# Four input splits made during the last attention pair, and the last down tiles' second parts on VectorE

### What does this kernel compute?

```python
# q, k, v: (4, 8, 576, 64), s: (4, 8, 576); x: (2304, 512); d_ff = 1536
def _attn_ref(q, k, v, s):
    scores = scale * np.matmul(q, k.transpose(0, 1, 3, 2))
    s_pos = np.maximum(s, 0.0)
    cum = np.cumsum(s_pos, axis=-1)
    bias = -(cum[:, :, :, None] - cum[:, :, None, :])
    scores = np.where(causal, -1000000000.0, scores + np.minimum(bias, 0.0))
    scores = scores - np.max(scores, axis=-1, keepdims=True)
    attn = np.exp(scores)
    attn = attn / (np.sum(attn, axis=-1, keepdims=True) + 1e-09)
    return np.matmul(attn, v)

def _moe_ref(x, w_gate, w_val, w_out, rms_g):
    rms = np.sqrt(np.mean(x * x, axis=-1, keepdims=True) + 1e-06)
    xn = x / rms * rms_g
    g = xn @ w_gate
    silu = g * (1.0 / (1.0 + np.exp(-g)))
    return silu * (xn @ w_val) @ w_out

def _moe2_ref(x, w_gate, w_val, w_out):      # the same without the norm
    ...

def reference(...):
    attn_out = _attn_ref(...)
    x = attn_out.transpose(0, 2, 1, 3).reshape(B * S, H * D)
    return _moe2_ref(_moe_ref(x, ...), ...)
```

### What does the change do?

Splits `XW` 0 to 3 of the third block are put into the attention after the square sum of pair 14, seven steps apart: ScalarE makes the first parts of B11, B22, T1 and B21, and VectorE the second parts of B11, B22 and T1 and the differences T1, T3 and T2. `b_sp` is laid out by blocks, and the attention's buffers are reordered, so that the first four blocks lie on buffers of the even pairs. The pieces of the norm stand 5 steps apart and not 9. In the down projection of phase 3, steps `XW` 4 to 7 and the weight blocks are spread anew, and the second parts of the down weight tiles 2 to 11 are made by VectorE and not by GpSimd, counted by a semaphore of their own. The indexing of `b_sp` in the matmul of the products is changed accordingly.

```diff
@@ -61,7 +61,7 @@
     PRODUCTS = {"P1": ("A11", "B11"), "P2": ("A12", "B21"), "P3": ("S4", "B22"), "P4": ("A22", "T4"),
                 "P5": ("S1", "T1"), "P6": ("S2", "T2"), "P7": ("S3", "T3")}
     A_PLACE = {x: n for n, x in enumerate(("A11", "A12", "S1", "A22", "S2", "S3", "S4"))}
-    B_PLACE = {x: n for n, x in enumerate(("B11", "B21", "B22", "T1", "T2", "T3", "T4"))}
+    B_PLACE = {x: n for n, x in enumerate(("B11", "B22", "T1", "B21", "T2", "T3", "T4"))}
 
     HALF_ROWS = ((0, 0), (0, 1), (1, 0), (1, 1), (1, 2), (1, 3), (0, 2), (0, 3))
 
...
@@ -134,7 +134,7 @@
         xn = [("XN", t, h, c) for h, c in HALF_ROWS]
         if t == STAGE1:
             weights = [[(x, t * MLPS, n, 0)] for x, n in (("WA", 0), ("WS", 0), ("WB", 0), ("WA", 1), ("WS", 1))]
-            return [[], xw[0], xw[1] + weights[0], xw[2] + weights[1], xw[3], xw[4] + weights[2], xw[5], xw[6], xw[7]] + weights[3:]
+            return [[], weights[0], xw[4] + weights[1], xw[5], xw[6] + weights[2], xw[7]] + weights[3:]
         return [[("R", t, 0, 0), ("R", t, 1, 0)], [("RV", t, 0, 0)], [("RV", t, 1, 0)], xn[:4], xn[4:]] + xw
 
     def winograd(ph):
...
@@ -238,7 +238,8 @@
 
     RING = ("T", "Q", "PV0", "PV1", "R2")
 
-    NORM_APART, RV_PARTS = 9, 4
+    NORM_APART, RV_PARTS = 5, 4
+    EARLY_BLOCKS, XW_APART = 4, 7
     att = list(attention_order())
     first = att.index(("SQ", BATCH_PAIRS - 1, 0, 0)) + 1
     order, rest = att[:first], att[first:]
...
@@ -265,6 +266,10 @@
             for x in norm:
                 at += NORM_APART
                 now.insert(at, x)
+
+            at = now.index(("SQ", PAIRS - 2, 0, 0)) + 1
+            for n in range(EARLY_BLOCKS):
+                now.insert(at + n * XW_APART, ("XW", STAGE1, n, 0))
         order += weave(mlp, now, ("D", t * MLPS + 1, 1, 0))
     assert not rest
 
...
@@ -413,14 +418,17 @@
 
         one = ExitStack()
         with one:
-            cum_bc = [sb(one, f"cum_bc{i}", [P, 2, FULL * P]) for i in range(2)]
-            cum_tail = sb(one, "cum_tail", [P, S])
+
             q_raw = [sb(one, f"q_raw{i}", [P, TILES, 2, D]) for i in range(2)]
             k_raw = [sb(one, f"k_raw{i}", [P, TILES, 2, D]) for i in range(2)]
-            v_f = [sb(one, f"v_f{i}", [P, 2, TILES, D]) for i in range(2)]
+            v_f, cum_bc, k_t, q_t = [], [], [], []
+            for i in range(2):
+                v_f.append(sb(one, f"v_f{i}", [P, 2, TILES, D]))
+                cum_bc.append(sb(one, f"cum_bc{i}", [P, 2, FULL * P]))
+                k_t.append(sb(one, f"k_t{i}", [P, 2, S], F32R))
+                q_t.append(sb(one, f"q_t{i}", [P, 2, FULL * P], F32R))
+            cum_tail = sb(one, "cum_tail", [P, S])
             pt_f = sb(one, "pt_f", [P, 2, PT_LEN])
-            k_t = [sb(one, f"k_t{i}", [P, 2, S], F32R) for i in range(2)]
-            q_t = [sb(one, f"q_t{i}", [P, 2, FULL * P], F32R) for i in range(2)]
             q_tail = [sb(one, f"q_tail{i}", [P, 2, P], F32R) for i in range(2)]
             probs = [sb(one, f"probs{i}", [P, P_LEN]) for i in range(SLOTS)]
             neg_max_all = sb(one, "neg_max", [P, SLOTS, 2])
...
@@ -443,7 +451,8 @@
         two = ExitStack()
         with two:
 
-            b_sp = sb(two, "b_sp", [P, 2, 7, 2, W], F32R)
+
+            b_sp = sb(two, "b_sp", [P, 7, 2, 2, W], F32R)
             a_sp = [sb(two, f"a_sp{i}", [P, 2, len(A_PLACE), 2, P], F32R) for i in range(GV_RING)]
             raw.append(sb(two, "raw3", [P, 2, KT, P]))
             s2 = sb(two, "s2", [P, 2, P])
...
@@ -642,7 +652,7 @@
             return bass.AP(base.tensor, base.offset, [base.ap[0], [XCOLS, 2], [step, 2], [1, W // 2]])
 
         def b_block(name, part):
-            return b_sp[:, part, B_PLACE[name], :, :].rearrange("p k (a w) -> p k a w", a=2)
+            return b_sp[:, B_PLACE[name], part, :, :].rearrange("p k (a w) -> p k a w", a=2)
 
         def y_block(ph, name):
 
...
@@ -764,6 +774,17 @@
             else:
                 eng.wait_ge(y_copied, y0[before] + bank + 1)
 
+
+
+        WO_DVE = range((STAGE1 * MLPS - 1) * FT + 2, STAGE1 * MLPS * FT)
+
+        def wo_split(n, eng):
+
+            if n in WO_DVE:
+                eng.wait_ge(wo_lo_dve_done, n - WO_DVE.start + 1)
+            else:
+                eng.wait_ge(wo_lo_done, n + 1 - (len(WO_DVE) if n >= WO_DVE.stop else 0))
+
         def down_read(n, eng):
 
             ph, f = divmod(n, FT)
...
@@ -822,7 +843,7 @@
                     elif kind == "gv":
                         sp.wait_ge(gv_lo_done, n + 1)
                     else:
-                        sp.wait_ge(wo_lo_done, n + 2)
+                        wo_split(n + 1, sp)
                     load_raw(k)
 
             sp.dma_start(s_in, sf).then_inc(s_loaded, 16)
...
@@ -999,7 +1020,7 @@
                                                 ALU.subtract).then_inc(wb_lo_done, 1)
                 elif kind == "WO":
                     wo_lo(a * FT + b)
-                elif kind == "D":
+                elif kind == "D" and a * FT + b + 2 not in WO_DVE:
                     wo_lo(a * FT + b + 2)
 
         @block.vector
...
@@ -1147,8 +1168,14 @@
                         u_lo(a, b - 1)
                 elif kind == "D" and winograd(a):
                     u_lo(a, b + 2)
-                elif kind == "D" and b == 0:
-                    u_lo(a, FT - 1)
+                elif kind == "D":
+                    if b == 0:
+                        u_lo(a, FT - 1)
+                    n = a * FT + b + 2
+                    if n in WO_DVE:
+                        dve.wait_ge(wo_hi_done, n + 1)
+                        nc.vector.tensor_tensor(wo_sp[n % WO_RING][:, LO, :], raw_tiles("wo", n),
+                                                wo_sp[n % WO_RING][:, HI, :].bitcast(FP32), ALU.subtract).then_inc(wo_lo_dve_done, 1)
                 elif kind == "US":
                     u_lo(a, b)
                 elif kind == "RV2":
...
@@ -1389,7 +1416,11 @@
                             act.wait_ge(p_ready["P3"], step2(ph, 0))
                             act.wait_ge(blocks_done, (ph - STAGE1 * MLPS) * 7)
                         else:
-                            act.wait_ge(ring_done, RINGS)
+                            act.wait_ge(ring_ready, max(ring_use["Q", PAIRS - 1, 2, 0], ring_use["PV0", PAIRS - 2, 0, 0]) + 1)
+                            act.wait_ge(s_ready, unit(PAIRS - 2, 0) + 1)
+                            act.wait_ge(z_done, 2 * (unit(PAIRS - 2, 0) + 1))
+                    if a == STAGE1 and b == EARLY_BLOCKS:
+                        act.wait_ge(ring_done, RINGS)
                     for name in {0: ("B11",), 1: ("B22",), 2: ("T1",), 3: ("B21",), 4: ("T2",), 5: ("T3",), 6: ("T4",)}.get(b, ()):
                         split_hi(ph, name)
                 elif kind == "Y":
...
@@ -1705,7 +1736,7 @@
                 elif kind == "DL":
                     if b == 0:
                         pe.wait_ge(u_lo_done, (a + 1) * FT)
-                        pe.wait_ge(wo_lo_done, (a + 1) * FT)
+                        wo_split((a + 1) * FT - 1, pe)
                     for f in range(FT - LAST_F, FT):
                         mm = down(a, f, b, False, f == FT - 1)
                     mm.then_inc(acc_ready, 1)
```

More of the change, by code:

```diff
@@ L541, in attention_moe_program @@
         wo_lo_done = sem("wo_lo_done")
+        wo_lo_dve_done = sem("wo_lo_dve_done")
         gate_ready = sem("gate_ready")
@@ L1686, in _ @@
                         mm = nc.tensor.matmul(psum[:, bank, 0:W], a_sp[n % GV_RING][:, w, A_PLACE[a_name], kt, :],
-                                              b_sp[:, x, B_PLACE[b_name], kt, :], start=fresh and m == 0, stop=m == len(todo) - 1,
+                                              b_sp[:, B_PLACE[b_name], x, kt, :], start=fresh and m == 0, stop=m == len(todo) - 1,
                                               skip_group_check=not fresh)
@@ L1692, in _ @@
                         pe.wait_ge(u_lo_done, a * FT + b + 1)
-                        pe.wait_ge(wo_lo_done, a * FT + b + 1)
+                        wo_split(a * FT + b, pe)
                     for acc in down_accs(kind, a):
```

### Where does the old version spend its time?

The page is one execution under the profiler, slowest core; times in us unless marked ns, Lnnn a source line. Parts: engine busy times, 40 slices in busy tenths (PEclk is TensorE's granted clock), DMA queues, the critical chain, the costliest instruction groups (busy, mean ns, idle before and its releaser), DMA issues.

```text
span 1108.9 us, 19209 instructions
## 1 busy us (share of the span) xinstructions
PE 1069.8 (96%) x6152; PEld 956.4 (86%) x6152; DVE 692.3 (62%) x1331; ACT 615.2 (55%) x1316; POOL 708.0 (64%) x758
## 2 busy tenths in 40 slices
PE   7988999999999999997899999999999999999998
PEld 3656998997888887885799999999779999999986
DVE  5666642455355535676588745887877875488742
ACT  3776563655466657664455544556545655366532
POOL 2674575756566864677688682786836878258731
PEclk9988999999999999999999999999999999999999
DMA  5753554444545552422322231123231223112211
GB/s 136 182 138 94 142 146 126 108 126 128 167 125 138 139 147 76 117 70 85 108 72 66 90 95 39 49 67 95 86 104 39 77 77 95 57 40 77 77 39 57
DMA packets 183619, 108.07 MB, mean 97 GB/s; under 512 B 64800, under 2 KB 163104, under 8 KB 183520
## 3 DMA queue, kind: packets, MB, share of 16 engines
q1 hardware_dynamic: 182304, 106.55, 33.9%
q10 hardware_dynamic: 1216, 0.30, 0.1%
HBM read 102.02 MB, written 4.79 MB: 96 GB/s over the span
## 4 chain that ended last, share of the span: by engine, by line
PE 45%; DVE 5%; issue 2%; POOL 1%; ACT 1%; DMA 1%; SPq 0%; DVEq 0%; ACTq 0%; POOLq 0%
PE psum L1686 30%; PE psum L1516 15%; DVE x_t L1168 1%; DVE u_sp L1031 1%; DVE x_t L1054 0%; DVE sq_sum L1113 0%; DVE a_sp L1215 0%; DVE b_sp L1039 0%; PE psum L1646 0%; DMA out<-u_gate_val 0%; POOL a_sp L998 0%; DMA raw<-in_moe_w_val 0%; DVE u_gate_val L1244 0%; POOL s L985 0%; ACT wo_sp L1295 0%
## 5 line engine op out<-in xcount | busy, mean ns | idle before, releaser
L1686 PE MATMUL psum<-b_sp,a_sp 128*128 128x384 f32 x2016 | 353.2, 335 | 2.7 <-ACT p L1432 1.3
L1686 PEld LDWEIGHTS psum<-b_sp,a_sp 128*128 128x128 f32 x2016 | 348.8, 188 | 6.6 <-issue 3.9
L1646 PE MATMUL psum<-xs,gv_sp 128*128 128x384 f32 x1152 | 235.4, 347 | 0.1
L911 POOL TENSOR_TENSOR wo_sp<-raw,wo_sp 128x512 fp32r<-128x512 f32 x96 | 135.0, 1410 | 113.1 <-ACT wo_sp L1295 113.0
L1646 PEld LDWEIGHTS psum<-xs,gv_sp 128*128 128x128 f32 x1152 | 194.9, 188 | 10.3 <-issue 5.8
L1516 PE MATMUL psum<-wo_sp,u_sp 128*128 128x512 f32 x648 | 157.8, 402 | 11.2 <-POOL wo_sp L911 10.4
L904 POOL TENSOR_TENSOR gv_sp<-raw,gv_sp 128x1024 fp32r<-128x1024 f32 x48 | 116.1, 2419 | 72.5 <-ACT gv_sp L1288 72.3
L1516 PE MATMUL psum<-u_sp,wo_sp 128*128 128x384 f32 x864 | 161.0, 341 | 0.3 <-POOL wo_sp L911 0.3
L1516 PEld LDWEIGHTS psum<-wo_sp,u_sp 128*128 128x128 f32 x648 | 122.5, 191 | 44.1 <-issue 13.9
L1516 PEld LDWEIGHTS psum<-u_sp,wo_sp 128*128 128x128 f32 x864 | 150.4, 188 | 3.2 <-issue 2.7
L1031 DVE TENSOR_TENSOR u_sp<-u_raw,u_sp 128x384 fp32r<-128x384 f32 (+1 forms) x96 | 106.7, 1111 | 63.2 <-ACT u_sp L1305 62.4
(11 more groups left out here) (121 smaller groups left out, 1469.4 us busy)
## 6 DMA issues: line engine op xcount, KB each, us to landing
raw<-in_moe_w_gate SPq DMA_DIRECT2D x96, 256.0 KB, 3.0
raw<-in_moe_w_val SPq DMA_DIRECT2D x96, 256.0 KB, 3.4
raw<-in_moe_w_out SPq DMA_DIRECT2D x96, 256.0 KB, 3.0
cum_bc<-cum_scratch SPq DMA_DIRECT2D x30, 256.0 KB, 4.0
cum_tail<-cum_scratch SPq DMA_DIRECT2D x30, 144.0 KB, 3.8
k_raw<-in_k SPq DMA_DIRECT2D x32, 128.0 KB, 2.4
v_f<-in_v SPq DMA_DIRECT2D x32, 128.0 KB, 2.6
q_raw<-in_q SPq DMA_DIRECT2D x30, 128.0 KB, 2.8
```

The costliest lines, as they stand in the source:

```text
L911: nc.gpsimd.tensor_tensor(wo_sp[n % WO_RING][:, LO, :], raw_tiles("wo", n), wo_sp[n % WO_RING][:, HI, :].bitcast(FP32), ALU.subtract).then ...
L1646: mm = nc.tensor.matmul(psum[:, bank, 0:W], w_sp[:, w, int(g), kt, :], x_sp[:, x, kt, c * W:(c + 1) * W], start=kt == 0 and (w, x) == PASS ...
L1686: mm = nc.tensor.matmul(psum[:, bank, 0:W], a_sp[n % GV_RING][:, w, A_PLACE[a_name], kt, :], b_sp[:, x, B_PLACE[b_name], kt, :], start=fre ...
```

### What were the times without the change?

| | |
|---|---|
| time, median of 3 runs | 1110.79 us (1110.72 to 1111.58) |
| the profiled execution: time, span | 1110.9 us, 1108.9 us |
| TensorE matmul busy | 1069.8 us (96%), x6152 |
| VectorE busy | 692.3 us (62%) |
| ScalarE busy | 615.2 us (55%) |
| GpSimd busy | 708.0 us (64%) |
| chain that ended last, by engine | PE 45%, DVE 5%, POOL 1%, ACT 1%, DMA 1% |

### Did it help?

The kernel needs nearly the same time, 0.33% less.

The changed kernel takes 1107.56 us (median of 7, 1106.49 to 1110.48) where the kernel before takes 1110.93 us (median of 7). The ratio is 0.9967, with a 95% interval of 0.9958 to 0.9976: faster by 0.33%, some 3.4 to 3.7 us. The forecast was 1103.3 us in a range of 1100.3 to 1107.8 us: the median lies at the slow end of the range, and the gain is 3.4 us by the medians where 7.5 us were forecast.

The account below looks back on a forecast made before the run. The prediction took TensorE to be held up by the down projection's split weights: at most 11.6 us to win, less some 2 us of waits and 2 us lost in attention, leaving 7.5 us: 1103.3 us, between 1100.3 and 1107.8 us.

Parts of the forecast that it names:

- Where the time was: Down projection of phase 3: TensorE's 9.3 us wait for second parts plus 2.3 us of slow clock, at most 11.6 us.
- The cause: Ahead of the down projection, VectorE's norm pieces (5.29 us) and splits delay GpSimd; moved parts cost at most 12.3 us there.
- The waits that stay: Down projection: some 2 us of the gain stay as waits, from VectorE's line of splits and the weight loads.
- The loss in the attention: Last attention pairs: TensorE loses 2 us because VectorE and ScalarE have splits in their in-order queues.
- The rival: Before 510 us normed pieces and splits stall TensorE, crowded VectorE keeps the old wait: about 1114 us; slower 0.07.

### Why was the prediction right or wrong?

The main cause of the measured 0.33% is one part of the change, the ten second parts (remainders) of the down weight tiles that went from GpSimd to VectorE. With that part alone the kernel took 1107.58 us against 1111.5 us of the kernel before beside it, ratio 0.9963, the same as the whole change (0.9967). With the rest of the change and without that part it took 1113.83 us, ratio 1.0019.

- **Where the time was.** The forecast put the upper bound at 11.6 us: 9.3 us for which TensorE waits for second parts, and 2.3 us lost at the low clock in the down projection of phase 3. This was right. The stretch from the first down matmul to the next phase's first matmul was 39.07 us long before. With the early splits three steps apart and not seven, and the weights loaded in their old order, it came to 29.26 us with 1.9 us of waits left, so about 27.4 us is its length without waits, 11.7 us under that of before.
- **The cause, which failed.** The forecast said that the cause lay ahead of GpSimd, in VectorE's queue of norm pieces and splits, and that the parts would only fill the room that these leave, at up to 1.23 us each. The runs showed that clearing that queue was not enough and that GpSimd's own load counted. With the norm and the splits moved but the parts left on GpSimd, VectorE was busy for 22.65 us of the stretch and not 29.80 us, and TensorE still waited 9.7 us: the part behind its longest wait began right behind four additions and subtractions of weight blocks on GpSimd. And the two engines lengthen each other's instructions. Beside GpSimd a split took 2.03 us and a difference 2.03 us; with the ten parts off GpSimd and nothing else moved they took 0.945 and 0.944 us, and a part took 0.69 us. VectorE's busy time in the stretch then fell from 29.80 to 26.72 us although it had ten parts more. What the shorter instructions and what the way out of GpSimd's queue brought is not separated. The norm pieces did cost waits, though five pieces, 5.82 us together, stood ahead of the splits and not four with 5.29 us: moved alone they cut TensorE's waits from 9.3 to 6.3 us. But the attention lost about as much, and the ratio was 0.9987. All splits put back late gave 0.9959, no worse than the change.
- **The waits that stay, the mis-sized term.** The forecast left some 2 us of wait in the down stretch; 6.1 us stayed. Half of it, 3.03 us, came from the splits that were to be early. The forecast counted four of seven as moved into the attention; on VectorE none was, the first ran at 508.76 us and the first down matmul at 507.06 us. Spaced seven steps apart, the third and fourth step fell behind the attention's last step, and their two splits and two differences stood for 6.3 us (512.33 to 518.60 us) in VectorE's queue ahead of one weight part. With the steps three apart, that wait was gone. Another 1.72 us came with the load of the last two down weight tiles, which the new order of steps put behind the next phase's gate and value weights: it was issued at 530.31 us, and ScalarE waited 4.55 us for it. With the loads in the old order as well, 1.9 us of wait were left, the size that the forecast had. This term, 4.1 us too small, is nearly all of the 4.3 us between the forecast and the measured median.
- **The loss in the attention.** The forecast took off 2 us for splits in the queues of VectorE and ScalarE. The first down matmul did start 2.2 us later, but as the sum of 1.7 us won ahead of the last pair and 3.9 us lost in it, and through other work: the norm moved alone lost 4.1 us there, and all splits late or three steps apart made 0.6 us of difference. That the size came out was luck. The lost part is a wait of 2.94 us for one softmax step that stood behind a VectorE subtraction stretched from 0.55 to 2.67 us beside one of GpSimd, behind which it fell by being 0.9 us late, and the matmuls behind it at a clock of 0.83 from 480 to 490 us. The won part is mostly a wait of 1.46 us for function tables that ScalarE loaded four times before and twice after, which the forecast had not seen; the start of that pair also varies by about 1.4 us between traces of equal work.
- **The rival.** The forecast's other outcome was a slower kernel, about 1114 us, by a stalled attention and a crowded VectorE that keeps the old wait. The stall came, and was paid for. The crowding did not come as feared, as VectorE's instructions became shorter. With the parts left on GpSimd 1113.83 us was measured, near that price, with the same stall and a wait of 9.7 us, but a wait for GpSimd and not for VectorE.

### What carries over to other kernels?

When two engines that read two operands each from SBUF are both busy, take the durations of the same instruction with and without the neighbour before costing a move between them: here moving ten subtractions from GpSimd to VectorE made VectorE's load lighter, 26.72 us busy and not 29.80 us. After inserting steps "early" into an ordered list, look where the last of them lands, and what else the order drives, here the queue of loads; a step that overruns the end stands in front of the work it was to relieve. And undo the parts of a change one by one: here the moved norm and the early splits brought nothing together, and cost 0.2% without the third part.

### What did the runs show of the hardware?

- A VectorE subtraction of 128x384 that takes 0.55 us alone took 2.67 us when it began 0.13 us after a GpSimd subtraction of 128x1024 of 2.38 us, and ended 0.42 us behind it. A tiny VectorE scale of 128x2, 0.16 us elsewhere, took 2.33 us at 496.81 us beside GpSimd's 2.42 us from 496.69 us, and ended 0.03 us behind it. In both cases the length follows the rest of GpSimd's instruction and not the size of VectorE's own.
- The granted clock after a gap did not go by the gap's length alone. After 3.03 us of waiting (changed kernel, 519.88 us) 36 matmuls ran at full clock; after 2.94 us (changed kernel, 480.01 us) the clock was 0.66 over 480 to 485 us; after 2.36 us (the early splits three steps apart, 536.33 us) 18 took 5.83 us and not 4.4 us, with a clock of 0.66 over 535 to 540 us; after 1.72 us (changed kernel, 536.37 us) 18 took 4.44 us. What decides between them these traces don't show.
